# Closing the engines' block of a long attention and mixture-of-experts kernel without GpSimd's drain

**Profiler page.** The page is one execution under the profiler, slowest core; times in us unless marked ns, Lnnn a source line. Parts: engine busy times, 40 slices in busy tenths (PEclk is TensorE's granted clock), DMA queues, the critical chain, the costliest instruction groups (busy, mean ns, idle before and its releaser), DMA issues.

```text
span 1296.0 us, 29582 instructions
## 1 busy us (share of the span) xinstructions
PE 1249.2 (96%) x12138; PEld 1043.4 (81%) x12138; DVE 708.8 (55%) x1150; ACT 514.8 (40%) x882; POOL 577.1 (45%) x624
## 2 busy tenths in 40 slices
PE   5699999999999999999999999999999999999997
PEld 5688888877788778888877888888888888898886
DVE  7757665557555466554755556522364454625442
ACT  2323432353423444235432354333443344635442
POOL 2357334854249442494436834344454243323322
PEclk8699999999999999999999999999999999999998
DMA  7156324544255432544334333345454216434411
GB/s 241 35 135 205 107 80 130 182 127 74 69 145 160 139 76 72 153 154 140 67 111 125 101 107 74 90 115 189 128 106 138 103 39 212 153 140 133 144 34 31
DMA packets 69315, 154.41 MB, mean 119 GB/s; under 512 B 12306, under 2 KB 28601, under 8 KB 67785
## 3 DMA queue, kind: packets, MB, share of 16 engines
q1 hardware_dynamic: 63976, 141.04, 37.3%
q0 software_dynamic: 4352, 10.45, 2.5%
q10 hardware_dynamic: 864, 1.18, 0.5%
HBM read 139.59 MB, written 11.28 MB: 116 GB/s over the span
## 4 chain that ended last, share of the span: by engine, by line
PE 88%; DMA 4%; DVE 3%; issue 2%; ACT 1%; POOL 1%; SPq 1%; POOLq 0%; DVEq 0%; ACTq 0%
PE bank L1348 11%; PE bank L1350 10%; PE bank L1349 10%; PE bank L1335 10%; PE bank L1336 10%; PE bank L1337 10%; PE bank L1690 7%; PE bank L1705 3%; PE bank L1706 3%; PE bank L1712 3%; PE bank L1303 2%; PE bank L1262 2%; PE bank L1698 2%; PE bank L1153 1%; PE bank L1286 1%
## 5 line engine op out<-in xcount | busy, mean ns | idle before, releaser
L479 POOL TENSOR_TENSOR wsl<-raw,wsh 128x768 fp32r<-128x768 f32 x133 | 245.3, 1845 | 413.1 <-ACT wsh L609 413.0
L894 DVE SCALAR_TENSOR_TENSOR hl<-bank,hh 128x512 fp32r<-128x512 f32 x192 | 132.4, 690 | 385.3 <-ACT hh L613 382.4
L613 ACT ACTIVATE hh<-bank 128x512 fp32r<-128x512 f32 x192 | 114.8, 598 | 535.4 <-PE bank L1337 535.4
L1348 PE MATMUL bank<-hh,wsh 128*128 128x512 f32 x576 | 236.7, 411 | 0.9 <-DVE tmp L924 0.9
L1350 PE MATMUL bank<-hl,wsh 128*128 128x512 f32 x576 | 225.9, 392 | 0.0
L1349 PE MATMUL bank<-hh,wsl 128*128 128x512 f32 x576 | 225.6, 392 | 0.0
L1335 PE MATMUL bank<-xhl,wsh 128*128 128x512 f32 x576 | 224.3, 389 | 1.0 <-DMA xhl<-xhl 1.0
L1337 PE MATMUL bank<-xhl,wsl 128*128 128x512 f32 x576 | 224.1, 389 | 0.0
L1336 PE MATMUL bank<-xhl,wsh 128*128 128x512 f32 x576 | 224.1, 389 | 0.0
L609 ACT ACTIVATE wsh<-raw 128x768 fp32r<-128x768 f32 x192 | 160.7, 838 | 16.2 <-DMA raw<-in_w_soft 16.1
L1348 PEld LDWEIGHTS bank<-hh,wsh 128*128 128x128 f32 x576 | 108.4, 188 | 26.8 <-issue 2.3
(11 more groups left out here) (210 smaller groups left out, 1962.0 us busy)
## 6 DMA issues: line engine op xcount, KB each, us to landing
raw<-in_w_soft SPq DMA_DIRECT2D x192, 384.0 KB, 3.1
rawT<-in_w_top SPq DMA_DIRECT2D x64, 384.0 KB, 5.6
QP<-in_q SPq DMA_DIRECT2D x12, 512.0 KB, 7.1
pb<-p_scratch SPq DMA_DIRECT2D x24, 256.0 KB, 3.7
kT<-in_k SPq DMA_DIRECT2D x5, 1024.0 KB, 5.7
vN<-in_vn SPq DMA_DIRECT2D x6, 768.0 KB, 4.8
kN<-in_kn SPq DMA_DIRECT2D x6, 768.0 KB, 5.4
sq<-in_ks SPq DMA_DIRECT2D x5, 768.0 KB, 5.2
```

Of the source, the lines that this page charges most:

```text
L479: nc.gpsimd.tensor_tensor(wsl[:, n % WB, :], raw[:, n % RB, :], f32(wsh[:, n % WB, :]), ALU.subtract).then_inc(wlp_ok, 1)
L613: nc.scalar.activation(hh[:, n % 2, :], ps_h[n % 2][:, :], ACT.Relu).then_inc(hi_ok, 1)
L894: nc.vector.scalar_tensor_tensor(out=hl[:, n % 2, :], in0=ps_h[n % 2][:, :], scalar=0.0, in1=f32(hh[:, n % 2, :]), op0=ALU.max, op1=ALU.su ...
L1348: nc.tensor.matmul(o, wsh[:, w, cols], hh[:, n % 2, :], start=(f == 0), stop=False)
```

**Old kernel.**

| what | value |
|---|---|
| time, median of 3 runs | 1292.83 us (1291.25 to 1293.67) |
| the profiled execution's own time | 1297.74 us |
| its span | 1296.0 us, 29582 instructions |
| PE (TensorE) busy | 1249.2 us, 96% of the span |
| DVE (VectorE) busy | 708.8 us, 55% |
| ACT (ScalarE) busy | 514.8 us, 40% |
| POOL (GpSimd) busy | 577.1 us, 45% |
| the chain that ended last | PE 88%, DMA 4%, DVE 3%, issue 2% |

**Task.**

```python
def _attn_ref(q, k, v, beta):            # q, k, v: (4, 8, 768, 48)
    k_n = k / (np.linalg.norm(k, axis=-1, keepdims=True) + 1e-06)
    for t in range(S):
        kt, vt, bt = (k_n[:, :, t], v[:, :, t], beta[:, :, t, None])
        y[:, :, t] = np.einsum('bhd,bhde->bhe', q[:, :, t], state)
        v_old = np.einsum('bhde,bhd->bhe', state, kt)
        state = state + bt[:, :, :, None] * np.einsum('bhd,bhe->bhde', kt, vt - v_old)
...
def _moe_ref(x, domain_probs, w1, w2):   # x: (3072, 384), 4 experts, F = 1024
    p = domain_probs / (domain_probs.sum(-1, keepdims=True) + 1e-09)
    for e in range(E):
        h = np.maximum(x @ w1[e], 0.0)
        out += p[:, e:e + 1] * (h @ w2[e])
...
def _moe2_ref(x, expert_emb, tau, w1, w2):   # 8 experts, F = 1024
    expert_idx = np.argmax(logits, axis=1)
    ...
    for e in range(E):
        mask = expert_idx == e
        h = np.maximum(x[mask] @ w1[e], 0.0)
        out[mask] = gate_w[mask, None] * (h @ w2[e])
```

**Modification.** The block that holds the five engines' lists is opened with an argument that leaves GpSimd's drain out of the block's end. A drain is an instruction that holds an engine's list until the work issued before it is through. The engines still meet at the end of the block, by semaphores. Nothing in the lists themselves is changed.

```diff
@@ -1762,7 +1762,7 @@
                 tile_products(pe, g, e)
 
 
-    block = keep.enter_context(nc.Block())
+    block = keep.enter_context(nc.Block(no_gpsimd_drain=True))
 
     @block.sync
     def _(sp):
```

**Predicted.** The body was taken as bound by TensorE (busy 96%), the end by GpSimd's drain alone. 1292.83 us less 5.3 us for the drain outlasting the landing gave 1287.5; predicted 1287.6 us, range 1285.5 to 1292.6.

**After the run.** About level: a run takes 0.42% less time than it did.

| | before | with the change |
|---|---|---|
| time, median of 22 runs each | 1293.81 us (1291.25 to 1301.85) | 1288.89 us (1285.77 to 1293.62) |
| ratio, 95% interval | | 0.9958 (0.9947 to 0.9969) |
| profiled execution: time, span | 1297.74 us, 1296.0 us | 1290.71 us, 1289.0 us |
| from the start of the last scatter to the end of the span | 7.85 us | 2.65 us |

The account below looks back on a forecast made before the run.

Parts of the forecast that it names:

- The main cause: At the block's end, GpSimd's 7.702 us drain alone sets the end, outlasting the output's landing by about 5.3 us.
- The end of the path: Behind the last scatter, its landing at 1290.5 becomes the last wait, so 5.3 us are gained, not 7.7 us.
- the close of the meeting: Semaphore instructions of 17 to 51 ns after SyncE has seen the last landing, about 0.1 us together.
- the starting point: Time of the kernel before, 1292.83 us, from which the forecast subtracted 5.3 us.
- The body untouched: Nothing before the engines' meeting at the block's end is touched, so the matmuls should keep their pace.
- The strongest way to the other side: Program's end still waits for GpSimd's 7.7 us; 5.3 us return, time about 1292.8; within 0.2% was given 0.24.

**Why the prediction was right.**

**The main cause.** The prediction said that GpSimd's drain alone sets the end of the program. It did: the drain stood at the end of the engines' block with nobody else at work, and outlasted the landing of the output by 5.3 us (1295.8 against 1290.5). Without it the engines' meeting closes 0.3 us after SyncE has seen the last landing. Between the start of the last scatter and the end of the recorded span 7.85 us became 2.65 us, 5.2 us less, and the time fell by 5.4 us by the ratio (0.9958, 0.9947 to 0.9969). A single drain put back by hand, with the block's end in its new form, took 7.702 us again, and the kernel was as slow as before (ratio 0.9998, 0.9983 to 1.0013).

**The end of the path.** The prediction said that the last scatter and its landing would take the drain's place as the last wait, so that 5.3 us are gained and not the drain's whole 7.7 us. That is what the trace shows: SyncE's own drain, right behind the landing, stands 2.35 us after the start of the last scatter (1286.35 to 1288.7), and the end of the span 0.3 us later. The scatter itself landed 2.1 us after its start, not 2.4 us, which was the median of the last two; the moment of SyncE's end, which the sum used, was right. The term that was sized low is the close of the meeting, put at 0.1 us and measured at 0.3 us; it had taken 0.2 us in the kernel before, from the drain's end at 1295.8 to 1296.0. Against this stands a slip in the sum: from 1296.0 to the predicted 1290.6 is 5.4 us and not 5.3. The slip and the low term nearly cancel: 5.3 us were forecast, and 5.2 us were measured between the last scatter's start and the end of the span. The time of 1287.6 us came out 1.3 us too low at 1288.89 us, and 1.0 us of that is the starting point: the median of 3 runs was 1292.83 us, that of 22 runs 1293.81 us.

**The body untouched.** The lists ahead of the block's end are the same. The recorded span fell by 7.0 us, of which 1.8 us are ahead of the last scatter. Runs of the changed kernel lie up to 7.85 us apart, so this is no sign of an effect of the change.

**The strongest way to the other side.** It was that GpSimd's 7.7 us are work of its own, for which the program's end, outside the recorded span, would wait all the same. Half of it is true: the drain is more than a wait for the last scatter. Its time did not come back, though: the timed execution was 1.7 us longer than its span both before (1297.74 against 1296.0 us) and after (1290.71 against 1289.0 us), and in the 22 runs of the changed kernel the two are never more than 2.3 us apart.

**What the drain was busy with,** which the prediction left open. It isn't a fixed price, nor the wait for the last scatter: begun after that scatter had landed, the drain still took 6.606 us. Six drains in one kernel showed that it goes with the number of indirect DMAs that GpSimd has issued since its last drain: 1.7 to 1.8 us beyond the work in hand with 20 of them, 4.9 us with 59 and 0.053 us with none; with the 6.6 us behind 80 that is some 0.083 us for each. Neither the time nor the number of GpSimd's instructions since the last drain orders them so: the 1.7 to 1.8 us followed 976 us with 473 instructions, the 4.9 us 288 us with 117. The test of this was to leave the old block's end alone and to put a drain behind every tile's scatter in the loop, 24 more in all, where GpSimd waits for TensorE in any case. The final drain then took 0.053 us, the tail 2.72 us, and the kernel was 0.59% faster than before (ratio 0.9941, 0.9919 to 0.9964), like the changed one. So the 5.2 us were the part of a debt of 80 DMAs that outlasted the last landing, settled at the one place where nothing hid it. The Trainium skill ("VectorE: DVE Perf Modes", The DRAIN you can't avoid) describes drains that the runtime puts at a program's beginning and end as constant at about 12 ns on all five engines. The drains of this block's end are the block's own and no such constant: SyncE's 7 ns is near that figure, but the four others took from 0.374 us on ScalarE to 7.702 us on GpSimd.

**What is not settled.** The runs show that the drain's cost grows with the count and that it is nearly the same for small and large rows. All the indirect DMAs have 128 rows, so it may be a cost per DMA or per row moved. What GpSimd does in that time was not seen: no instruction of its own stands in the profile there. The Trainium skill's page "DMA: Bandwidth & Descriptors" (SWDGE vs HWDGE vs iDMA) says that GpSimd itself writes the descriptors of its DMAs into rings in SBUF, one pair per operation. That these rings are what a drain works off is a guess; no run here shows them.

**What to carry to other kernels.**

Look at what closes the program: the rows of the block's closing line, against the moment at which the last output has landed. If the landing of the output is already waited for by a named semaphore, as it is here by SyncE for the last scatter and the last gather, the output doesn't need GpSimd's drain; whether the drain serves anything else was not looked into. The most that leaving it out can give is the stretch between that landing and the drain's end (here 5.3 of 7.7 us, of which 5.2 us were gained). Where a drain has to stay, it lasts until the DMAs under way have landed and at least some 0.083 us for each indirect DMA since the last drain, and an earlier drain at a place where GpSimd waits anyway makes the last one cheap. Such a drain can itself be long when a landing is slow: up to 7.252 us here, which cost this kernel no time that shows.

**What the runs showed of the hardware that was not expected.**

- A GpSimd drain took 0.053 us with nothing behind it, 0.172 us behind a small memset, and 6.606 us after 80 indirect DMAs that had all landed, about 0.083 us for each since the last drain.
- It also waits for landings: behind a single gather that took 6.6 us to land, the drain lasted 6.895 us, and 23 drains with two DMAs each ended about 0.1 us after the later of the two had landed.
- 24 drains in idle time made the kernel faster, since they shortened the one that was in nobody's shadow from 7.702 to 0.053 us.
